# Attention of all three token tiles as one stream ahead of the two networks, with the queries' high parts cast by GpSimd

### What does this kernel compute?

```python
def _attn_ref(q, k, v, n_sink, window):          # q, k, v: (2, 8, 768, 64)
    scores = scale * np.matmul(q, k.transpose(0, 1, 3, 2))
    keep = is_sink | in_window                   # key < 4, or 0 <= query - key < 128
    scores = np.where(keep, scores, -1000000000.0)
    scores = scores - np.max(scores, axis=-1, keepdims=True)
    a = np.exp(scores)
    a = a / (np.sum(a, axis=-1, keepdims=True) + 1e-09)
    return np.matmul(a, v)

def _moe_ref(x, w_in, w_out):                    # 512 -> 2048 -> 512
    h = x @ w_in
    g = np.where(h >= 1, h, np.where(h <= -1, 0.0, (h + 1) ** 2 / 4.0))
    return g @ w_out

def _moe2_ref(x, w_gate, w_val, w_out):          # 512 -> 1536 -> 512
    gate = 1.0 / (1.0 + np.exp(-(x @ w_gate)))
    return (gate * (x @ w_val)) @ w_out
```

### Which lines change?

The attention of all three tiles is laid out as one list of 96 units, with one table of lags in place of two. Behind it, eight products of the first network on tile 0 are placed at the end of the list, and then the networks run with nothing beside them. The first network's 32 weights get a slot each (13 early, 18 late and one that lies over the output's buffer), so they are loaded once and kept for all three tiles; the eight weights that are cut during attention are cut by VectorE. From the third job on the high parts of q are cast by GpSimd instead of ScalarE, and all low parts of q are subtracted by VectorE, those from the third job on no longer by GpSimd.

```diff
-EARLY, LATE, STAGES, GDEPTH, PTN, OUTS, VALUES, RAWS = 13, 18, 3, 3, 3, 4, 3, 3
-EARLY_QUERIES = 2
+EARLY, LATE, EXTRA, STAGES, GDEPTH, PTN, OUTS, VALUES, RAWS = 13, 18, 1, 3, 3, 3, 4, 3, 3
...
-ALONE = dict(scores=0, neg=.5, exp=1, high_q=.1, high_k=.1, low_q=.6, low_k=.6, load=1, gather=1.9, turn_sinks=3.2, copy_sinks=3.5, weigh_sinks=4.3, turn=2.1, copy=2.5,
-             weigh=4, norm=4.6, turn_x=6.3, high_x=6.6, low_x=7.1, values=4.1, sinks=1.5)
-BESIDE = dict(scores=0, neg=0.3, exp=1.2, high_q=1.1, high_k=-1.5, low_q=0.95, low_k=1.75, load=3.6, gather=3, turn_sinks=6, copy_sinks=6.1,
-              weigh_sinks=8, turn=5.25, copy=5.3, weigh=8.3, norm=8.3, turn_x=10.5, high_x=10.8, low_x=10.7, values=10.6, sinks=9.9)
-FIRST_STAGES, FIRST_CUTS = (8, 10, 12), (17, 21, 25, 29, 33)
-CUT_BESIDE, CUT_AFTER = 3, 2
+LAGS = dict(scores=0, neg=0.5, exp=1, high_q=0.1, high_k=0.1, low_q=0.8, low_k=0.6, load=2, gather=2.1, turn_sinks=3.2, copy_sinks=2.9,
+            weigh_sinks=4.3, turn=2.3, copy=2.7, weigh=4.2, norm=4.6, turn_x=6.3, high_x=6.6, low_x=7.7, values=6.1, sinks=1.5)
+FIRST_STAGES, FIRST_CUTS = (8, 10, 12), tuple(30 + 8 * n for n in range(8))
+
+FIRST_UPS, UP_PACE = 95.6, .6
+CUT_AFTER = 2
...
     def plan_weights(self):
-        rings = [{"up": 3, "down": 3}, {"up": 4, "down": 2}]
-        lists = [list(range(EARLY)), list(range(EARLY, EARLY + LATE)) + list(range(EARLY))]
+        rings = [{"up": 0, "down": 0}, {"up": 4, "down": 2}]
+        lists = [list(range(EARLY + LATE + EXTRA)), list(range(EARLY + LATE))]
...
     def tick(self):
         self.place += 1
-        if self.can_cut() and self.place % (CUT_BESIDE if self.beside else CUT_AFTER) == 1:
+        if self.attended and self.can_cut() and self.place % CUT_AFTER == 1:
             self.cut_weights()
         while self.due and self.due[0][0] <= self.place:
             self.due.pop(0)[1]()
-        while self.beside and self.beside[0][0] <= self.place - self.begun:
-            self.beside.pop(0)[2]()
...
     def lay_out(self):
...
-        early = self.attention(0, pace=1, **ALONE)
+        early = self.attention(**LAGS)
...
+        self.layout["up"] = [0, 1, 2, 3]
+        first = [(f, kc) for f in range(2) for kc in range(geo.kc)]
+        for n, (f, kc) in enumerate(first):
+            early.append((FIRST_UPS + UP_PACE * n, 7, lambda f=f, kc=kc: self.up(0, 0, f, "in", kc, kc + 1)))
+            if kc == geo.kc - 1:
+                early.append((FIRST_UPS + UP_PACE * n, 8, lambda f=f: self.activate(0, 0, f)))
+        for _, _, action in sorted(early, key=lambda a: a[0:2]):
             action()
+        self.attended, self.cutter = True, "scalar"
...
-                if t + 1 < geo.nt:
-                    self.layout = {"S": [2], "T": [2], "O": [3], "X": [3], "up": [0, 1, 7] if t == 0 else [0, 1]}
-                    self.beside = self.attention(t + 1, pace=3.5, **BESIDE)
...
+        more = ExitStack()
+        wh_extra = sbuf(more, "weight_high_extra", [P, EXTRA, 512], F32R)
+        wl_extra = sbuf(more, "weight_low_extra", [P, EXTRA, 512], F32R)
+        more.close()
         ostage = sbuf(ctx, "out_stage", [P, OUTS, DM])
...
# VectorE
-                elif kind == "low_q" and at[0] < EARLY_QUERIES:
+                elif kind == "low_q":
                     low_q(*at)
...
# ScalarE
-                if kind == "high_q":
+                if kind == "high_q" and at[0] < 2:
                     high_q(*at)
...
# GpSimd
-            def low_q(j, n=0):
...
-                gps.tensor_tensor(qcut[HD:P, i, q1:q2], qraw[:, j % RAWS, q1:q2], qcut[0:HD, i, q1:q2].bitcast(F32),
-                                  ALU.subtract).then_inc(sem["s_low_q"], 1)
+            def high_q(j):
+                own.wait_ge(*landed("q", 16, j, 0))
+                own.wait_ge("s_qk", geo.last_unit(j - 2) + 1)
+
+                own.wait_ge("s_high_q", geo.cut_before(2))
+                gps.tensor_copy(qcut[0:HD, j % 2, 0:geo.keys_of(j)[0]],
+                                qraw[:, j % RAWS, 0:geo.keys_of(j)[0]]).then_inc(sem["s_high_q"], 1)
...
-                if kind == "low_q":
-                    low_q(*at)
+                if kind == "high_q" and at[0] >= 2:
+                    high_q(*at)
```

More of the change, by code:

```diff
@@ L189, in plan_weights @@
                         loads.append((slot, net, t, f, kind, side))
[L190 to L196, removed]
+        self.loads = loads
         self.cut_no, self.slot_free, self.owner, self.queued = {}, {}, {}, set()
@@ L256, in turn_x, with attention @@
         self.emptied[b] = ("s_x_low0", t * self.geo.kc + kc + 1)
-    def attention(self, t, pace, **lag):
+    def attention(self, **lag):
         geo = self.geo
-        units = [u for u, (j, _) in enumerate(geo.units) if geo.job(j)[2] == t]
         due = []
@@ L266, in place @@
             due.append((at + lag[stage], len(due), action if action else lambda: self.add(stage, *what)))
-        for m, u in enumerate(units):
-            j, n = geo.units[u]
-            at, kc, b = m * pace, geo.jobs[j][1] // geo.per, geo.job(j)[3]
+        for u, (j, n) in enumerate(geo.units):
+            at, kc, t, b = u, geo.jobs[j][1] // geo.per, *geo.job(j)[2:4]
             pair = t * geo.kc + kc
@@ L276, in attention @@
             if n == 0 and j + 1 < len(geo.jobs):
-                begin = at + (2 * pace if j == 0 else 0)
+                begin = at + (2 if j == 0 else 0)
                 for stage in ("high_q", "high_k", "low_q", "low_k"):
@@ L298, in attention @@
                 place(at, "norm", pair)
-                place(at, "turn_x", action=lambda kc=kc: self.turn_x(t, kc))
+                place(at, "turn_x", action=lambda t=t, kc=kc: self.turn_x(t, kc))
                 place(at, "high_x", t, kc)
                 place(at, "low_x", t, kc)
-        due.sort(key=lambda a: a[0:2])
         return due
@@ L391, in lay_out @@
         self.attended, self.cutter = False, "vector"
-        self.place, self.begun, self.beside, self.due, self.placed = 0, 0, [], [], set()
-        early = self.attention(0, pace=1, **ALONE)
+        self.place, self.due, self.placed = 0, [], set()
+        early = self.attention(**LAGS)
         early.append((.5, 1, lambda: self.add("later_masks")))
@@ L398, in lay_out @@
             early.append((at, 6, self.cut_weights))
-        self.layout["up"] = [0, 1, 7]
-        *before, turn, high, low = sorted(early, key=lambda a: a[0:2])
-        for _, _, action in before:
-            action()
[L404 to L408, removed]
+        self.layout["up"] = [0, 1, 2, 3]
[5 more added lines that the diff above has]
+        for _, _, action in sorted(early, key=lambda a: a[0:2]):
+            action()
+        self.attended, self.cutter = True, "scalar"
         waiting = []
@@ L411, in lay_out @@
         for net, t, f in steps:
-            if net == 0 and f == 0:
-                if t + 1 < geo.nt:
-                    self.layout = {"S": [2], "T": [2], "O": [3], "X": [3], "up": [0, 1, 7] if t == 0 else [0, 1]}
-                    self.beside = self.attention(t + 1, pace=3.5, **BESIDE)
[L416 to L422, removed]
+            if (net, t, f) not in self.g_no:
                 for kind in geo.kinds[net][:-1]:
                     self.up(net, t, f, kind)
+                self.activate(net, t, f)
             final = f == geo.chunks[net] - 1
[L426 to L432, removed]
             waiting.append((net, t, f))
-            keep = 0 if (net, t, f) == steps[-1] else LAG - 1 if final else LAG + 1 if (net, t, f) == (0, 0, 2) else LAG
+            keep = 0 if (net, t, f) == steps[-1] else LAG - 1 if final else LAG
             while len(waiting) > keep:
@@ L438, in lay_out @@
                 self.queued.add(("down", *w))
-        assert self.cuts == len(self.loads) and not self.beside
+        assert self.cuts == len(self.loads)
 class Engine:
@@ L520, in build @@
         wl_late = sbuf(ctx, "weight_low_late", [P, LATE, 512], F32R)
+        more = ExitStack()
+        wh_extra = sbuf(more, "weight_high_extra", [P, EXTRA, 512], F32R)
+        wl_extra = sbuf(more, "weight_low_extra", [P, EXTRA, 512], F32R)
+        more.close()
         ostage = sbuf(ctx, "out_stage", [P, OUTS, DM])
         bank = [ctx.enter_context(nc.psum_tensor(f"bank{i}", [P, 512], F32)) for i in range(8)]
-        slot_high = [wh_early[:, s, :] for s in range(EARLY)] + [wh_late[:, s, :] for s in range(LATE)]
-        slot_low = [wl_early[:, s, :] for s in range(EARLY)] + [wl_late[:, s, :] for s in range(LATE)]
+        slot_high = [wh_early[:, s, :] for s in range(EARLY)] + [wh_late[:, s, :] for s in range(LATE)] + [wh_extra[:, s, :] for s in range(EXTRA)]
+        slot_low = [wl_early[:, s, :] for s in range(EARLY)] + [wl_late[:, s, :] for s in range(LATE)] + [wl_extra[:, s, :] for s in range(EXTRA)]
         sinks_f, window_f = limf[:, 0, 0:1], limf[:, 1, 0:1]
@@ L849, in high_q @@
                 own.wait_ge(*landed("q", 16, j, n))
-                if j >= 2:
```

(12 more changed lines are left out.)

### Where does the old version spend its time?

One profiled execution on the slowest core, in us unless ns is written; L12 is line 12 of the kernel. 1 busy time (PEld: TensorE's weight loads), 2 busy tenths in 40 slices (PEclk: granted clock), 3 DMA queues, 4 the chain that ended last, 5 costly groups with the idle time before them and its releaser, 6 DMA issues.

```text
span 699.2 us, 9072 instructions
## 1 busy us (share of the span) xinstructions
PE 678.4 (97%) x3275; PEld 548.4 (78%) x3275; DVE 271.6 (39%) x554; ACT 296.0 (42%) x671; POOL 259.5 (37%) x213
## 2 busy tenths in 40 slices
PE   7997999999899998999999999999999999999998
PEld 5886878787778786878887888888888888888886
DVE  5757355545644644437455341111131111211111
ACT  5875466565644555545455451112321122321122
POOL 4775346564523354246587640002220002300021
PEclk9999999999999999999999999999999999999999
DMA  4754143253312222124454440002130002410011
GB/s 134 199 158 124 50 125 103 78 160 100 107 41 83 72 73 76 46 75 121 121 153 142 133 115 1 0 1 61 45 121 0 1 1 61 124 41 1 1 30 60
DMA packets 66844, 54.87 MB, mean 78 GB/s; under 512 B 4656, under 2 KB 54192, under 8 KB 66800
## 3 DMA queue, kind: packets, MB, share of 16 engines
q1 hardware_dynamic: 66112, 53.91, 27.0%
q10 hardware_dynamic: 688, 0.39, 0.2%
HBM read 54.81 MB, written 3.15 MB: 83 GB/s over the span
## 4 chain that ended last, share of the span: by engine, by line
PE 82%; DVE 6%; ACT 4%; DMA 3%; POOL 2%; issue 2%; DVEq 0%; ACTq 0%
PE bank L583 24%; PE bank L585 23%; PE bank L584 23%; PE bank L637 4%; PE bank L619 2%; DMA weight_stage<-in_w_in 2%; DVE half_activated L810 2%; PE bank L606 2%; PE bank L658 1%; POOL weight_low_early L1003 1%; DVE g_full L817 1%; PE bank L607 1%; POOL weight_low_late L1003 1%; DVE g_low L822 1%; ACT probT L890 1%
## 5 line engine op out<-in xcount | busy, mean ns | idle before, releaser
L1003 POOL TENSOR_TENSOR weight_low_early<-weight_stage,weight_high_early 128x512 fp32r<-128x512 f32 x122 | 162.8, 1343 | 344.6 <-ACT weight_high_early L915 342.4
L817 DVE TENSOR_TENSOR g_full<-bank,half_activated 128x512 f32<-128x512 f32 x84 | 58.0, 691 | 205.7 <-PE bank L585 193.6
L583 PE MATMUL bank<-x_high,weight_high_early 128*128 128x512 f32 x324 | 132.0, 407 | 0.6 <-POOL weight_low_early L1003 0.6
L585 PE MATMUL bank<-x_high,weight_low_early 128*128 128x512 f32 x324 | 127.2, 392 | 0.0
L584 PE MATMUL bank<-x_low,weight_high_early 128*128 128x512 f32 x324 | 126.8, 391 | 0.0
L933 ACT CAST g_high<-g_full 128x512 fp32r<-128x512 f32 x84 | 52.1, 620 | 131.4 <-DVE g_full L817 130.1
L822 DVE TENSOR_TENSOR g_low<-g_full,g_high 128x512 fp32r<-128x512 f32 x84 | 70.5, 839 | 50.0 <-ACT g_high L933 49.9
L915 ACT CAST weight_high_early<-weight_stage 128x512 fp32r<-128x512 f32 x117 | 70.8, 619 | 42.5 <-PE bank L585 18.0
L583 PE MATMUL bank<-g_high,weight_high_early 128*128 128x512 f32 x192 | 79.7, 415 | 0.0
L585 PE MATMUL bank<-g_high,weight_low_early 128*128 128x512 f32 x192 | 75.2, 392 | 0.0
L584 PE MATMUL bank<-g_low,weight_high_early 128*128 128x512 f32 x192 | 75.1, 391 | 0.0
(11 more groups left out here) (89 smaller groups left out, 1014.7 us busy)
## 6 DMA issues: line engine op xcount, KB each, us to landing
weight_stage<-in_w_mid SPq DMA_DIRECT2D x42, 256.0 KB, 2.7
weight_stage<-in_w_in SPq DMA_DIRECT2D x40, 256.0 KB, 2.9
weight_stage<-in_w_out SPq DMA_DIRECT2D x22, 256.0 KB, 2.7
weight_stage<-in_w_gate SPq DMA_DIRECT2D x18, 256.0 KB, 2.9
weight_stage<-in_w_val SPq DMA_DIRECT2D x18, 256.0 KB, 2.9
out<-out_stage SPq DMA_DIRECT2D x12, 256.0 KB, 2.1
k_raw<-in_kT SPq DMA_DIRECT2D x16, 165.0 KB, 3.1
q_raw<-in_qT SPq DMA_DIRECT2D x15, 128.0 KB, 3.1
```

The lines of the kernel that those rows point to most:

```text
L583: ten.matmul(dst, lhs[0], rhs[0], start=first, stop=False)
L585: return ten.matmul(dst, lhs[1], rhs[0], start=False, stop=last)
L817: vec.tensor_tensor(gfull[:, i, :], bk[:, :], half[:, i, :], ALU.max if net == 0 else ALU.mult).then_inc(sem["s_full"], 1)
L1003: gps.tensor_tensor(slot_low[slot], wstage[:, n % STAGES, :], slot_high[slot].bitcast(F32), ALU.subtract).then_inc(sem["s_weight_low"], 1)
```

### What were the times without the change?

| | before |
|---|---|
| time, median of 3 runs (range) | 703.21 us (701.96 to 703.35) |
| profiled execution: its time, its span | 700.99 us, 699.2 us |
| TensorE matmuls (PE) busy | 678.4 us, 97% |
| VectorE (DVE) busy | 271.6 us, 39% |
| ScalarE (ACT) busy | 296.0 us, 42% |
| GpSimd (POOL) busy | 259.5 us, 37% |
| transfers | 54.87 MB, 78 GB/s mean |

### Did it help?

New time over old: 1.0072, so slower.

| | before | after |
|---|---|---|
| time, median, side by side | 702.59 us | 707.18 us |
| ratio, 95% interval | | 1.0072 (1.0058 to 1.0085), slower by 0.7% |
| profiled span | 699.2 us | 705.2 us |
| PE, DVE, ACT, POOL busy | 678.4, 271.6, 296.0, 259.5 us | 682.3, 284.7, 253.2, 176.3 us |
| transfers | 54.87 MB | 41.75 MB |

What follows compares the result with a forecast made beforehand. TensorE was taken to set the end behind attention: last pair's cast at 121.6 us, 555.9 us of networks remaining, 677.5, end 680.9, plus 4.0 above the span 684.9, plus 2 for VectorE and tile 1's smaller jobs: 687 us, range 681 to 697.

Steps and rivals of the forecast that it cites:

- The networks need 561.4 us in either kernel: Networks on TensorE: 816 products of three matmuls, 2,448 in all at 229.4 ns each, need 561.4 us before and after.
- The stream goes at 1.122 us a unit throughout: Attention: after the first pair's cast at 22.9 us, eleven pairs of 8 units at 1.122 us end at 121.6 us.
- VectorE near its limit costs 2 us more: Attention stream: VectorE, busy for 11.5 of 14 us, and the smaller jobs of tile 1 add 2 us.
- The strongest way to the other side: Tile 1's two-block jobs await GpSimd's cast, then VectorE's subtraction, before scores: 1.33 us a unit, about 705 us; slower 0.09.
- Times stand 4.0 us above the span: Whole kernel: measured time exceeds the profiled span by 4.0 us, taking the end at 680.9 us to 684.9 us.

### Why was the prediction wrong?

The main cause: in the one stream of attention the cuts of q and k (the casts and subtractions that split them into high and low parts) on GpSimd and VectorE, not TensorE, set the pace of tiles 1 and 2, and nothing is there to fill TensorE's waits. GpSimd's subtraction of k, called k_low, is the largest part, by its own time and by the time for which it blocks VectorE. With it all but left out in these tiles, the kernel took 694.86 us (0.9898 of before) instead of 707.18 (1.0072), and the last pair of heads ended 13.6 us earlier, of the 19.7 us by which it came later than forecast.

- *The networks need 561.4 us in either kernel.* Nearly right. From the last pair's cast to the end it took 563.9 us, where 559.3 were forecast. The rate read from a stretch, 436 matmuls in 100 us, was slightly high: the 2,424 matmuls behind that cast, as many as forecast, kept TensorE busy for 559.5 us, 230.8 ns each in place of 229.4, which is 3.6 of these 4.6 us. One idle stretch of 0.9 us (180 to 190 us) is nearly all the rest.
- *The stream goes at 1.122 us a unit throughout.* This is the step that failed. The pace was taken from two pairs of tile 0 with other engines on q, and carried to 64 units of other shapes. The stream took 1.35 us a unit from the first pair's end to the last's ((141.3 - 22.5) / 88): tile 0 at the forecast pace, tiles 1 and 2 at 45.9 and 45.2 us in place of 35.9. It was not denser than attention had been before: the kernel before spent 1.40 us a unit, counted as its span less 3.4 us without TensorE at the end and the 561.4 us of the networks; counted alike, it is now (705.2 - 3.4 - 561.4) / 96 = 1.46 us.
- *VectorE near its limit costs 2 us more.* The place was right and the size wrong. The subtraction of 64x512 took 1,832 ns in the mean because VectorE stands still, with the instruction begun, until GpSimd's k_low has ended; it finished 0.55 us after k_low each time. Made to run ahead of k_low, it took 685 ns. The Trainium skill says the same (SBUF — State Buffer, "Who interferes with whom"): a VectorE instruction with two inputs in SBUF contends with a GpSimd instruction that reads SBUF, and the later one waits for the whole of the other. The trace agrees, with those 0.55 us.
- *But the blocking of the subtraction alone is not the loss.* With k_low put behind it the kernel took 704.38 us: tile 0 ended 3.2 us earlier and tile 2 took 4.5 us less, but tile 1 took 3.3 us more. A job there has two blocks, and the next job's cast waits until the scores of the job before the running one are done (q and k are double buffered). In the changed kernel k_low runs beside the subtraction and blocks it; put behind, it lengthens the row of steps ahead of the scores, and it blocks VectorE's cast of the next job's k instead (128x396: 630 ns for 362). So no run shows what all the blocking costs by itself, apart from k_low's place in the row.
- *The strongest way to the other side* (1.33 us a unit, 705 us) came true, in size and nearly in mechanism. It named the cast and the subtraction ahead of two-block jobs; the runs add k_low, and tile 2 with its jobs of four blocks. Any slower time had been given a chance of 0.09.
- *Moving the cast to GpSimd.* It costs a little, if anything: with the cast back on ScalarE the kernel took 704.57 us, 1.0046 of before against 1.0072, and the intervals overlap. The other half of the move helps: with the old engines for both, the one stream took 712.11 us. So the one stream with the old engines is 1.6% slower than the kernel before, and the new engines win part of that back.
- *The clock.* The forecast has no term for it. TensorE's granted clock averaged 0.81 from 50 to 95 us, which means stretches at 1.2 GHz in place of 2.4 (from 66 to 74 us it was 0.50), after waits at the starts of jobs that lasted from 1.1 to 2.4 us. It is not the main cause: idle matmuls in the waits held it at 1.00, and the time was 706.18 us. It does cost time once k_low is put behind the subtraction: there the same idle matmuls brought tile 1 from 49.2 to 46.6 us and the kernel from 704.38 to 701.44 us, level with the kernel before (0.9989).
- *Times stand 4.0 us above the span.* Too much: the 4.0 us set a median of several runs against the span of another execution, which itself took only 1.8 us more than its span (700.99 and 699.2 us). After the change the median stood 2.0 us above the profiled span (707.18 and 705.2). The 20 us of the miss are 19.7 in the stream and 4.6 behind it, less 2.0 here and the 2 allowed for VectorE.

Why the kernel before suffered less from the same cuts: its units of tiles 1 and 2 stood among the networks' products. This stretch of it, 110 to 140 us, has a unit's work on every engine and TensorE busy for 29.54 of 30 us at full clock (us by PE, PE's loads, DVE, ACT, POOL; clock; transfers):

```profile
110.00:140.00 30.00, 29.54 (x158) 23.26 (x157) 17.33 (x40) 17.68 (x48) 17.57 (x16) 1.00 0.36 99
```

A late cut there costs nothing, because the next networks' product runs meanwhile. In one stream alone it is TensorE's idle time. That is argued from the two traces; no run mixed the streams anew. Nor was the kernel before free of such waits: from 50 to 80 us its TensorE was busy for 25.71 of 30 us. No run took away the cuts of the eight weights either, which stand in the same row (GpSimd's subtraction of 128x512 took 1,321 ns in the mean). Also open: the 6.1 us by which the last pair stays behind the forecast without k_low. Most lie in tile 1, where GpSimd then waits 11.3 us for q's transfers, but no run took those waits away.

### What carries over to other kernels?

A pace measured on the first tile holds for the next ones only if the jobs have the same shape; count, for the smallest job, the row of small steps that must end before its first matmul, and set it against the job's matmuls. Work that is bound by a row of small steps on several engines may be better laid beside a dense stream of matmuls than ahead of it, as the two traces here suggest. Before VectorE and GpSimd are given operations that start on the same event, see whether one stretches the other; the busy share counts the standing still as work. When one of them is moved, look at what it meets next.

### What did the runs show of the hardware?

- VectorE's time blocked by GpSimd is shown as busy time of the instruction: the same 64x512 subtraction is listed at 1,832 ns and, with no k_low beside it, at 685.
- One-input casts within SBUF are stretched too: VectorE's cast of weights (128x512) took 422 ns in the changed kernel, where none met k_low, and 944 in the mean where k_low had been put behind and met some of them. One begun at 96.57 us took 1.57 us and ended 0.29 us after the k_low beside it. VectorE's masking of the scores, which reads one input from PSUM, stayed at 423 ns in both.
- Three idle matmuls at each start of a job raised the granted clock from 0.66 to 1.00 in the worst stretch (65 to 80 us), and the time hardly followed (706.18 us for 707.18); with k_low put behind it followed more (701.44 us for 704.38).
